# Transposing q, k and the output in 32-row blocks on VectorE in an attention and feed-forward kernel

**Profiler page.** One profiled execution on the slowest core, in us unless ns is written; L12 is line 12 of the kernel. 1 busy time (PEld: TensorE's weight loads), 2 busy tenths in 40 slices (PEclk: granted clock), 3 DMA queues, 4 the chain that ended last, 5 costly groups with the idle time before them and its releaser, 6 DMA issues.

```text
span 709.1 us, 9708 instructions
## 1 busy us (share of the span) xinstructions
PE 695.4 (98%) x3451; PEld 613.9 (87%) x3451; DVE 521.7 (74%) x833; ACT 475.2 (67%) x659; POOL 69.7 (10%) x105
## 2 busy tenths in 40 slices
PE   7999999999999999999999999999999999999997
PEld 5665799888899999999999999999999989999996
DVE  4898999998998888789775978788877774442000
ACT  6999699899877487888877548888876632331000
POOL 4432100001110000001010000001101000000000
PEclk9999999999999999999999999999999999999999
DMA  6356377898688675566566375558574446566542
GB/s 145 78 149 163 125 239 261 258 293 270 214 248 256 212 226 194 172 224 191 179 170 209 112 231 198 159 165 263 166 217 136 170 154 221 211 233 251 209 177 79
DMA packets 120543, 138.79 MB, mean 196 GB/s; under 512 B 70840, under 2 KB 96272, under 8 KB 114352
## 3 DMA queue, kind: packets, MB, share of 16 engines
q1 hardware_dynamic: 116304, 130.93, 57.4%
q0 software_dynamic: 3264, 7.02, 3.4%
q10 hardware_dynamic: 928, 0.23, 0.1%
HBM read 107.39 MB, written 30.76 MB: 195 GB/s over the span
## 4 chain that ended last, share of the span: by engine, by line
PE 84%; DVE 11%; issue 2%; ACT 2%; DMA 1%; SPq 0%; POOL 0%; DVEq 0%; POOLq 0%; ACTq 0%
PE acc_ps L450 19%; PE acc_ps L449 19%; PE acc_ps L451 19%; PE o_ps L401 4%; PE s_ps L380 4%; PE s_ps L386 4%; PE o_ps L422 3%; PE o_ps L426 3%; DVE w_pair L884 2%; PE t_ps L364 2%; DVE prob_lo L765 2%; PE acc_ps L533 2%; DVE e_sb L865 1%; DVE q_los L746 1%; PE den_ps L440 1%
## 5 line engine op out<-in xcount | busy, mean ns | idle before, releaser
L449 PE MATMUL acc_ps<-g_hi,w_pair 128*128 128x448 f32 x384 | 141.0, 367 | 0.0
L450 PE MATMUL acc_ps<-g_lo,w_pair 128*128 128x448 f32 x384 | 140.8, 367 | 0.0
L451 PE MATMUL acc_ps<-g_hi,w_pair 128*128 128x448 f32 x384 | 140.7, 366 | 0.0
L449 PE MATMUL acc_ps<-x_hi,w_pair 128*128 128x448 f32 x379 | 139.7, 369 | 1.0 <-DVE e_sb L865 1.0
L451 PE MATMUL acc_ps<-x_hi,w_pair 128*128 128x448 f32 x379 | 138.8, 366 | 0.0
L450 PE MATMUL acc_ps<-x_lo,w_pair 128*128 128x448 f32 x379 | 138.8, 366 | 0.0
L625 ACT ACTIVATE prob<-s_ps,tanh_scale 112x896 f32<-112x896 f32 x78 | 78.2, 1002 | 20.4 <-PE s_ps L386 20.3
L628 ACT ACTIVATE prob<-prob,cap_sb 112x896 f32<-112x896 f32 x84 | 87.8, 1046 | 2.7
L674 ACT ACTIVATE e_sb<-acc_ps 128x448 f32<-128x448 f32 x64 | 34.6, 541 | 78.9 <-PE acc_ps L451 66.1
L765 DVE TENSOR_TENSOR prob_lo<-prob,prob_hi 112x896 fp32r<-112x896 f32 x72 | 78.1, 1084 | 1.9 <-ACT prob_hi L636 1.6
L449 PEld LDWEIGHTS acc_ps<-x_hi,w_pair 128*128 128x128 f32 x379 | 71.2, 188 | 8.6 <-DVE w_pair L884 1.3
(11 more groups left out here) (90 smaller groups left out, 1088.0 us busy)
## 6 DMA issues: line engine op xcount, KB each, us to landing
w_pair<-w_split SPq DMA_DIRECT2D x48, 768.0 KB, 4.9
w_pair<-w_split SPq DMA_DIRECT2D x36, 1024.0 KB, 5.0
w_split<-w_pair SPq DMA_DIRECT2D x16, 768.0 KB, 5.2
w_split<-w_pair SPq DMA_DIRECT2D x12, 1024.0 KB, 7.8
w_raw<-in_moe_w_in SPq DMA_DIRECT2D x16, 384.0 KB, 3.9
w_raw<-in_moe_w_out SPq DMA_DIRECT2D x12, 512.0 KB, 5.8
qk_nat<-in_q SPq DMA_DIRECT2D x48, 112.0 KB, 3.1
v_nat<-in_v SPq DMA_DIRECT2D x48, 112.0 KB, 3.1
```

The costliest lines, as they stand in the source:

```text
L449: nc.tensor.matmul(acc[:, 0:S], wh, rows_hi(a), start=first and a == 0, stop=False)
L450: nc.tensor.matmul(acc[:, 0:S], wh, rows_lo(a), start=False, stop=False)
L451: last = nc.tensor.matmul(acc[:, 0:S], wl, rows_hi(a), start=False, stop=final and a == blocks[-1])
```

**Timings so far.**

| what | value |
|---|---|
| median of 3 runs | 713.03 us |
| the profiled execution: time, span | 710.93 us, 709.1 us |
| TensorE (PE) busy | 695.4 us, 98% |
| VectorE (DVE) busy | 521.7 us, 74% |
| ScalarE (ACT) busy | 475.2 us, 67% |
| GpSimd (POOL) busy | 69.7 us, 10% |
| chain that ended last | PE 84%, DVE 11%, issue 2%, ACT 2%, DMA 1% |
| granted TensorE clock | 0.999 of full speed |
| DMA | 120,543 packets, 138.79 MB; hardware queue 57.4%, software queue 3.4% of 16 engines |

**Task.**

```python
# q, k, v: (4, 12, 448, 64) f32: batch, head, token, dimension of a head; cap = 30
scores = np.matmul(q, k.transpose(0, 1, 3, 2)) / np.sqrt(64)
scores = cap * np.tanh(scores / cap)
scores = scores - np.max(scores, axis=-1, keepdims=True)
attn = np.exp(scores)
attn = attn / (np.sum(attn, axis=-1, keepdims=True) + 1e-09)
x = np.matmul(attn, v).transpose(0, 2, 1, 3).reshape(1792, 768)
h = x @ w_in                                   # w_in (768, 2048)
g = np.where(h > 0.0, h, np.exp(np.minimum(h, 0.0)) - 1.0)
out = g @ w_out                                # w_out (2048, 768)
```

**Change tried.** VectorE has a transposition that turns each block of 32 rows and 32 columns by itself. q is loaded so that each block already lies on the 32 partitions on which it has to end (pieces of 32 numbers), twice, for the two halves of the partitions; k is loaded for two heads at once, twice each, with a shift of 32 columns for every second group of 32 partitions. One VectorE transposition then makes the whole of a head's q, and one the k of two heads. An output tile is turned by one VectorE transposition from PSUM into `y_rows`, which now keeps blocks of 32 columns, and the stores write pieces of 32 numbers from SyncE's queue. TensorE's transpositions, ScalarE's copy of the output tile and the doubling of q on GpSimd and ScalarE are gone.

```diff
...
-    q_t = q.rearrange("b h (p c) d -> b h p c d", c=NT)
-    k_t = k.rearrange("b h (p c) d -> b h p c d", c=NT)
-    v_t = v.rearrange("b h (p c) d -> b h p c d", c=NT)
+    q_t = q.rearrange("b h (i t) (a j) -> b h a i t j", t=BLOCKS, j=BLK)
+    k_t = k.rearrange("b h (i t) d -> b h i (t d)", t=BLOCKS)
+    v_t = v.rearrange("b h (c p) d -> b h p c d", c=NT)
     w_in_t = w_in.rearrange("(kc p) f -> p kc f", p=P)
     w_out_t = w_out.rearrange("(kf p) c -> p kf c", p=P)
-    out_t = out.rearrange("(b p c) m -> b p c m", b=B, c=NT)
+    out_t = out.rearrange("(b i t) (c r j) -> b r i t c j", b=B, t=BLOCKS, r=QUADS, j=BLK)
...
-        qk_nat = [sb(f"qk_nat{i}", [T, NT, 2, D]) for i in range(2)]
+        q_nat = [sb(f"q_nat{i}", [P, BLOCKS, BLK]) for i in range(2)]
+        k_nat = sb("k_nat", [P, BLK + BLOCKS * D])
+        k_cols = sb("k_cols", [P, S])
...
-        y_cols = [sb(f"y_cols{i}", [P, S]) for i in range(2)]
-        y_rows = sb("y_rows", [T, NT, DM])
+        y_rows = sb("y_rows", [P, BLOCKS, CO, BLK])
...
-        def turned_of(n):
-            return den_ps if n < H and n % 2 else t_ps
+        def q_cols(n):
+            return o_ps[0] if n == 1 else t_ps
+        def k_cols_of(n):
+            return den_ps if n < H else k_cols
+        def k_rows(n):
+            return (slice(0, D), slice(D, P)) if n % 2 == 0 else (slice(D, P), slice(0, D))
+        def q_quad(eng, n, r, loaded):
+            return eng.dma_start(q_nat[n % 2][r * BLK:(r + 1) * BLK, :, :],
+                                 q_t[n // H, n % H, r % 2]).then_inc(loaded, 16)
+        def k_quad(eng, n, r):
+            at = BLK * (1 - r % 2)
+            return eng.dma_start(k_nat[r * BLK:(r + 1) * BLK, at:at + BLOCKS * D],
+                                 k_t[n // H, n % H]).then_inc(k_loaded, 16)
...
+        def store_batch(eng, m, r):
+            return eng.dma_start(out_t[m, r].rearrange("i t c j -> i (t c) j"),
+                                 y_rows[r * BLK:(r + 1) * BLK, :, :, :].rearrange("i t c j -> i (t c) j"))
+        def store_tile(eng, m, c, r):
+            return eng.dma_start(out_t[m, r, :, :, c], y_rows[r * BLK:(r + 1) * BLK, :, c, :])
...
-            def load_qk(n):
-                b, s, i = n // H, n % H, n % 2
-                wait(sp, qk_transposed, n - 1)
-                for a, src in enumerate((q_t, k_t)):
-                    sp.dma_start(qk_nat[i][:, :, a, :], src[b, s]).then_inc(qk_loaded[i], 16)
+            def load_q(n):
+                wait(sp, q_turned, n - 1)
+                for r in range(QUADS):
+                    q_quad(sp, n, r, q_loaded[n % 2])
+            def load_k(n):
+                if n % 2 == 0:
+                    wait(sp, k_turned, n // 2)
+                for r in (2 * (n % 2), 2 * (n % 2) + 1):
+                    k_quad(sp, n, r)
...
+                    if b > 1 and 1 <= s <= QUADS:
+                        sp.wait_ge(y_rows_ready, (b - 1) * CO)
+                        store_batch(sp, b - 2, s - 1).then_inc(out_stored, 16)
...
-            for tiles, cols in ((CO - 1, slice(0, DM - P)), (CO, slice(DM - P, DM))):
-                sp.wait_ge(y_rows_ready, (B - 1) * CO + tiles)
-                sp.dma_start(out_t[B - 1][:, :, cols], y_rows[:, :, cols]).then_inc(last_stored, 16)
-            sp.wait_ge(last_stored, 32)
-            sp.wait_ge(out_stored, 32 * (B - 1))
+            for c in range(CO):
+                sp.wait_ge(y_rows_ready, (B - 1) * CO + c + 1)
+                for r in range(QUADS if c < CO - 1 else QUADS // 2):
+                    store_tile(sp, B - 1, c, r).then_inc(last_stored, 16)
+            sp.wait_ge(last_stored, 16 * QUADS * CO)
+            sp.wait_ge(out_stored, 16 * QUADS * (B - 1))
...
-            def transpose_qk(n):
-                i, turned = n % 2, turned_of(n)
-                pe.wait_ge(qk_loaded[i], 32 * (n // 2 + 1))
-                wait(pe, q_lo_ready, n - 1 if n < H else n)
-                for c in range(NT):
-                    src = qk_nat[i][:, c].rearrange("p a d -> p (a d)")
-                    last = nc.tensor.transpose(turned[:, c * T:(c + 1) * T], src, ident[0:T, 0:T])
-                last.then_inc(qk_transposed, 1)
...
-            def turn(m, c):
-                pe.wait_ge(y_copied, m * CO + c + 1)
-                for t in range(NT):
-                    last = nc.tensor.transpose(acc_ps[c % 2][0:T, t * P:(t + 1) * P],
-                                               y_cols[c % 2][:, t * T:(t + 1) * T], ident[:, :])
-                last.then_inc(y_turned, 1)
...
-                i, turned = n % 2, turned_of(n)
-                act.wait_ge(qk_transposed, n + 1)
+                i = n % 2
+                mine, _ = k_rows(n)
+                act.wait_ge(k_turned, n // 2 + 1)
                 wait(act, scores_ready, 2 * (n - 1))
-                nc.scalar.copy(k_stack[i][D:P, :], turned[D:P, 0:S]).then_inc(k_hi_ready, 1)
-                last = nc.scalar.copy(q_his[i][0:D, :], turned[0:D, 0:S])
-                if n >= H:
-                    last = nc.scalar.copy(q_his[i][D:P, :], turned[0:D, 0:S])
-                last.then_inc(q_hi_ready, 1)
+                nc.scalar.copy(k_stack[i][mine, :], k_cols_of(n)[mine, 0:S]).then_inc(k_hi_ready, 1)
+                act.wait_ge(q_turned, n + 1)
+                nc.scalar.copy(q_his[i][:, :], q_cols(n)[:, 0:S]).then_inc(q_hi_ready, 1)
...
-            def copy_y(m, c):
-                act.wait_ge(chunk_done, m * CHUNKS + KF + 2 * c + 2)
-                if c >= 2:
-                    act.wait_ge(y_turned, m * CO + c - 1)
-                nc.scalar.copy(y_cols[c % 2][:, :], acc_ps[c % 2][:, 0:S]).then_inc(y_copied, 1)
...
+            def turn_q(n):
+                dve.wait_ge(q_loaded[n % 2], 16 * QUADS * (n // 2) + 16 * (QUADS // 2))
+                if n < 2:
+                    dve.wait_ge(q_first_loaded[n], 16 * (QUADS // 2))
+                if n > 1:
+                    dve.wait_ge(q_lo_ready, n)
+                nc.vector.transpose(q_cols(n)[:, 0:S].rearrange("p (t i) -> p t i", i=BLK), q_nat[n % 2][:, :, :]).then_inc(q_turned, 1)
+            def turn_k(p):
+                dve.wait_ge(k_loaded, 16 * QUADS * (p + 1))
+                wait(dve, k_lo_ready, 2 * p)
+                rows = k_nat[:, BLK:BLK + BLOCKS * D].rearrange("p (t e) -> p t e", e=D)[:, :, 0:BLK]
+                keys = k_cols_of(2 * p)[:, 0:S].rearrange("p (c e t) -> p t c e", c=NT, t=BLOCKS)
+                nc.vector.transpose(keys, rows).then_inc(k_turned, 1)
             def split_qk(n):
-                i, turned = n % 2, turned_of(n)
+                i = n % 2
+                mine, other = k_rows(n)
                 dve.wait_ge(k_hi_ready, n + 1)
-                nc.vector.tensor_sub(k_stack[i][0:D, :], turned[D:P, 0:S],
-                                     k_stack[i][D:P, :].bitcast(F32)).then_inc(k_lo_ready, 1)
+                nc.vector.tensor_sub(k_stack[i][other, :], k_cols_of(n)[mine, 0:S],
+                                     k_stack[i][mine, :].bitcast(F32)).then_inc(k_lo_ready, 1)
                 dve.wait_ge(q_hi_ready, n + 1)
-                for rows in (slice(0, D), slice(D, P)):
-                    last = nc.vector.tensor_sub(q_los[i][rows, :], turned[0:D, 0:S],
-                                                q_his[i][0:D, :].bitcast(F32))
-                last.then_inc(q_lo_ready, 1)
+                nc.vector.tensor_sub(q_los[i][:, :], q_cols(n)[:, 0:S], q_his[i][:, :].bitcast(F32)).then_inc(q_lo_ready, 1)
+                if 0 < n < TOTAL - 1:
+                    turn_q(n + 1)
+                    if n % 2 == 1:
+                        turn_k((n + 1) // 2)
...
-            def copy_rows(m, c):
+            def turn_rows(m, c):
                 if c == 0:
-                    wait(dve, out_stored, 32 * m)
-                dve.wait_ge(y_turned, m * CO + c + 1)
-                nc.vector.tensor_copy(y_rows[:, :, c * P:(c + 1) * P],
-                                      acc_ps[c % 2][0:T, :].rearrange("p (t c) -> p t c", t=NT)).then_inc(y_rows_ready, 1)
+                    wait(dve, out_stored, 16 * QUADS * m)
+                dve.wait_ge(chunk_done, m * CHUNKS + KF + 2 * c + 2)
+                nc.vector.transpose(y_rows[:, :, c, :],
+                                    acc_ps[c % 2][:, 0:S].rearrange("p (t i) -> p t i", i=BLK)).then_inc(y_rows_ready, 1)
...
+            turn_q(0)
+            turn_k(0)
+            turn_q(1)
...
-            def double_q(n):
-                i = n % 2
-                pool.wait_ge(q_hi_ready, n + 1)
-                nc.gpsimd.tensor_copy(q_his[i][D:P, :], q_his[i][0:D, :].bitcast(F32)).then_inc(q_doubled, 1)
-                pool.wait_ge(q_doubled, n + 1)
...
```

More of the change, by code:

```diff
@@ L46 @@
 GAPS = (
-    [[[("yt", -1), ("h", 0)], [("h", 1)], [("h", 2)]]]
+    [[[("h", 0)], [("h", 1)], [("h", 2)]]]
     + [[[("h", t)], [("h", t + 1)], [("h", t + 2)]] for t in (3, 6, 9, 12)]
@@ L57 @@
```

(90 more changed lines are left out.)

**Outcome.** The kernel now needs 7.9% more time.

The changed kernel takes 768.93 us (median of 4 runs, 768.05 to 769.45), against 712.96 us before beside it: a ratio of 1.079, with a 95% interval of 1.078 to 1.081. It is 56 us slower, where 702 us had been forecast.

A forecast was written before the change was run, and what follows sets the result against it. TensorE was taken to bound the kernel from 155 us on, VectorE from 80 to 155 us, with TensorE, ScalarE and VectorE nearly full in the first 57 us. Sum: 713 - 22 + 2 + 4 + 1 + 4 = 702 us, range 690 to 719.

The forecast's parts named there:

- k is loaded only shortly before the transposition of its pair, so I expect it to stall there: 4 us.: First stage, where VectorE has under 0.4 us per head to spare: VectorE waits for k, adding 4 us.
- TensorE's gain, 21 us: Where TensorE bounds: removing transpositions of some 28 heads at 0.39 us and 23 output tiles at 0.44 us saves 21 us.
- VectorE's costs, 0.62 us a transposition: Each 448-column transposition costs 0.62 us; net 0.3 to 0.4 us per head, 2 us over five heads where VectorE bounds.
- 5 us forecast for start and first stage: Start grows 1 us as transpositions queue on VectorE; first stage grows 4 us as VectorE stalls for k.
- The packets: 85,000 more at 21 ns each: DMA: smaller q and output pieces add 112 us of 16 engines' time, 61% becoming 78%; late weights may cost 4 us.
- a slower end at 724 us: If 128 B packets cost twice 21 ns, transfers fill stretches from 107 us on, weights come late; slower by over 0.3%: 0.22.
- the last tile's way out: Kernel's end: the last output tile loses a ScalarE copy and a turn, saving 1 us.

**Why the prediction was wrong.**

The prediction was 702 us; the changed kernel took 768.93 us. **The main cause of the loss is that k arrives too late.** The new transposition takes the k of two heads at once, while SyncE still loads the second of them only one head ahead, in its order behind four transfers of q and behind waits of its own. With nothing changed but the order of SyncE's loads, k of both heads asked for together, ahead of q and the second one head earlier, the kernel took 704.35 us, 1% faster than before (ratio 0.988 to 0.991), and VectorE's waits for k, 65.4 us in the attention of batches 0 and 1, were gone. With k merely issued ahead of q it took 734.85 us.

- *"k is loaded only shortly before the transposition of its pair, so I expect it to stall there: 4 us."* This is the step that failed, and by its size. VectorE stood 23.8 us for k in batch 0 (the first stretch of the kernel, attention alone) and 41.6 us in batch 1 (the second, with the feed-forward of batch 0 in its gaps), and the two stretches grew by 28.9 and 41.8 us. The term treated the stall as a gap beside otherwise equal work. In fact it closes a loop: SyncE waits for a head's product, issues v, q and k (3.9 us until the first k transfer is on its way), k lands (2.6 us), VectorE, ScalarE and TensorE turn it into the next head's product, and SyncE waits for that. The two heads followed in the trace took 13.56 us by that loop, where the full engines of the kernel before needed 10.11 us.
- *No term for batch 1.* The forecast named the stall for the first stage alone. In batch 1 the loads stand in SyncE's queue behind stores of weights that wait for VectorE itself: the queue got past that wait at 134.3 us, k was issued at 139.5 us, and VectorE, which wanted it at about 138 us, had it transposed only from 143.2 us on. TensorE in turn stood 30.3 us (from 105 to 278 us) for the sums that VectorE makes behind that transposition. This is the larger part of the loss. From batch 2 on no weights are split (the last at 297 us), VectorE stood only 1.6 us more for k, and the change pays.
- *No term for the clock.* After standing, TensorE ran at the lower of its two levels, 1.2 in place of 2.4 GHz: with 0.35 us of work from 141 to 144 us, it had a granted clock of 0.50 from 144 to 150 us, and its products followed each other every 0.37 us there instead of every 0.20. Over the two stretches the granted clock was 0.88 and 0.89 of full on average. The Trainium skill says in "TensorE: Matmul & The Clock Gate", Part 1: The HAM clock gate: "the default state is throttled, and activity releases the throttle"; the trace agrees, with 0.37 us after a stall and 0.20 us in unbroken work. In batch 0 this was about 1.5 us of the loop: with q in large packets the stall was shorter, the granted clock stayed at 1.00, and the eight products between the new k and SyncE's next step took 2.9 instead of 4.4 us.
- *TensorE's gain, 21 us, by taking its transpositions away where it bounds the kernel.* The mechanism was right: the last three stretches, bounded by TensorE, became 4.7, 5.7 and 3.2 us shorter, but the size was too large. For a batch, twelve heads of 0.39 us and six output tiles of 0.44 us make 7.3 us; part of it came back as waits of TensorE for VectorE, 1.3 and 1.4 us beside the attention of batches 2 and 3, for the turning of the output tile whose bank it wants next.
- *VectorE's costs, 0.62 us a transposition.* Near for q (0.66 us) and an output tile (0.64 us); k's for two heads took 0.65 us in batch 0, but 0.95 us from batch 1 on. With k asked for earlier the VectorE-bound batch 1 took 172.1 us against 171.1. Batch 0 took 6.6 us more than before, against 5 us forecast for start and first stage, but not for the reason given: no wait for k was left, and VectorE stood 8.7 us for q, for which the forecast had no term.
- *The packets: 85,000 more at 21 ns each, 1,785 us of engine time, and a slower end at 724 us if those of 128 B took twice that.* The sum came out (89,120 more packets, and 1,798 us more of engine time: all queues together 71.4% of 16 engines over 766.2 us, against 61.3% over 709.1), but not by that price. By the packets' times in the trace, the 127,232 of 128 B took 14.0 ns each on average, 1,776 us; 43,008 fewer of 256 B made 737 us less, and 3,136 of 3,584 B, in which k is now loaded twice, took 796 us. So the condition of the slower end was not met. The packets did not fill the engines either: with k asked for earlier the busiest stretch ran at a share of 0.87 and lost 1.0 us. With q in 1,792-byte packets and k still late the kernel took 745.19 us. So small pieces made the lateness worse, by a longer issue ahead of k and the clock that went with it, but by themselves they aren't its cause. The Trainium skill's "DMA: Bandwidth & Descriptors", Specifications, gives 512 B as the least transfer for line rate. The trace agrees that smaller ones run below it, 128 B in 14.0 ns (9 GB/s on one engine) against 512 B in 31.4 ns (16 GB/s), but 3,072 B in 146 ns reached 21 GB/s, so in this mix of transfers 512 B was not yet the full rate. This did not decide the case: the two stretches with the most packets of 128 B beside full TensorE work were 4.7 and 5.7 us faster than before.

With k asked for earlier the kernel took 704.35 us, near the 702 us forecast, but this does not confirm the sum. It had 4 us for a stall that was then gone, and nothing for the wait for q that stood in its place; and of some 18 us counted for the last three stretches (24 heads, 17 output tiles and 1 us for the last tile's way out) 14.8 us came. The nearness is in part a balance of such errors.

**What to carry to other kernels.**

When a load gets a new consumer, recompute how far ahead it is asked for: an operation that takes two loads at once needs the second of them one step earlier than before, and it waits in its engine's order with everything behind it. Walk the issuing engine's queue in order, with its waits and the time of each issue (here some 0.6 us), and look for a loop from a load through the engines back to a wait in that queue; its length bounds the stage, however much room the engines have. A stall can cost more than its length where it lets TensorE's clock fall: here 1.5 us less of issue and landing made the loop 3.0 us shorter.

**What the runs showed of the hardware.**

- The issue of one q transfer (56 KB) held SyncE's queue for 0.62 us with 448 pieces of 128 B and 0.42 us with 32 pieces of 1,792 B (medians of 188; 0.57 to 2.49 us and 0.31 to 1.50 us). The issue of a k transfer, 32 pieces of 3,584 B in both kernels, went from 0.61 to 0.42 us with it (medians of 92), so an issue's time isn't set by its own pieces alone.
- A packet of 128 B took 14.0 ns of a DMA engine's time on average (127,232 in the changed kernel), one of 256 B 18.2 ns (64,512 in the kernel before).
- A VectorE transposition in blocks of 32 rows over 128 x 448 f32 took 0.65 us from SBUF into PSUM with a stride of 56 B between numbers, and 0.95 us with the same stride from SBUF into SBUF (the two k groups); from PSUM into SBUF in runs of 32 numbers it took 0.64 us. Whether the stride or the SBUF on both sides makes the second dearer, no run separates.
